# Seven half products for eight in the last two blocks of a fused attention and MLP kernel

**Profiler page.** How to read it: one execution, slowest core, us unless ns; L and a number is a source line. 1 busy time by engine, 2 the same in 40 slices (tenths; PEclk the granted TensorE clock), 3 DMA queues, 4 the chain that set the end, 5 groups by cost and what they waited for, 6 DMA issues and landing times.

```text
span 491.7 us, 10850 instructions
## 1 busy us (share of the span) xinstructions
PE 478.7 (97%) x4380; PEld 429.9 (87%) x4380; DVE 237.5 (48%) x495; ACT 201.6 (41%) x434; POOL 112.5 (23%) x188
## 2 busy tenths in 40 slices
PE   8688999999999999999999999999999999999997
PEld 7578898989989988999889889898998898999995
DVE  4847888454653644544635345435355253222220
ACT  3668476654633424525514444244355151211111
POOL 4788714323203303023022022022020110000000
PEclk9979999999999999999999999999999999999999
DMA  7994075133330230530300301101112000100001
GB/s 260 296 367 138 1 257 170 49 88 95 112 110 18 91 109 1 173 105 6 109 24 33 122 1 55 58 1 57 67 55 57 23 0 2 65 0 1 0 1 64
DMA packets 23729, 39.89 MB, mean 81 GB/s; under 512 B 2688, under 2 KB 12160, under 8 KB 23680
## 3 DMA queue, kind: packets, MB, share of 16 engines
q1 hardware_dynamic: 23680, 39.21, 25.1%
HBM read 34.48 MB, written 4.72 MB: 80 GB/s over the span
## 4 chain that ended last, share of the span: by engine, by line
PE 91%; DMA 3%; SPq 2%; DVE 1%; issue 1%; ACT 1%; POOL 1%; DVEq 0%; POOLq 0%
PE banks L731 40%; PE banks L716 39%; PE banks L666 2%; PE banks L647 2%; PE banks L586 2%; DMA v_win<-in_v_win 2%; PE banks L685 2%; PE banks L619 1%; PE banks L629 1%; PE banks L601 1%; SPq L334 1%; DMA w_out_raw<-in_w_out 1%; ACT w_in_high L1130 1%; POOL prob_pool L482 0%; POOL prob L474 0%
## 5 line engine op out<-in xcount | busy, mean ns | idle before, releaser
L716 PE MATMUL banks<-x_high,w_in_high 128*128 128x384 f32 x384 | 130.7, 340 | 1.8 <-DVE g_low L948 1.5
L946 DVE CAST g_high<-banks 128x384 fp32r<-128x384 f32 x96 | 53.3, 555 | 162.7 <-PE banks L731 121.3
L716 PE MATMUL banks<-x_high,w_in_low 128*128 128x384 f32 x384 | 129.4, 337 | 0.0
L716 PE MATMUL banks<-x_low,w_in_high 128*128 128x384 f32 x384 | 128.8, 335 | 0.0
L1139 ACT ACTIVATE banks<-banks 128x384 f32<-128x384 f32 x96 | 45.4, 476 | 194.2 <-PE banks L716 194.0
L731 PE MATMUL banks<-w_out_high,g_high 128*128 128x512 f32 x288 | 115.1, 400 | 0.0
L731 PE MATMUL banks<-w_out_high,g_low 128*128 128x512 f32 x288 | 113.4, 394 | 0.0
L731 PE MATMUL banks<-w_out_low,g_high 128*128 128x512 f32 x288 | 113.1, 393 | 0.0
L474 POOL TENSOR_TENSOR prob<-prob,small 128x432 f32<-128x432 f32 x24 | 22.7, 944 | 253.7 <-DVE small L907 253.7
L716 PEld LDWEIGHTS banks<-x_high,w_in_high 128*128 128x128 f32 x384 | 72.1, 188 | 5.9 <-DVE g_low L948 2.2
L716 PEld LDWEIGHTS banks<-x_low,w_in_high 128*128 128x128 f32 x384 | 72.1, 188 | 2.8
(11 more groups left out here) (72 smaller groups left out, 489.3 us busy)
## 6 DMA issues: line engine op xcount, KB each, us to landing
v_win<-in_v_win SPq DMA_DIRECT2D x24, 256.0 KB, 3.3
v_in<-in_v SPq DMA_DIRECT2D x32, 168.0 KB, 4.3
k_t<-in_k SPq DMA_DIRECT2D x16, 290.0 KB, 3.7
q_t<-in_q SPq DMA_DIRECT2D x24, 192.0 KB, 3.9
out<-stage SPq DMA_DIRECT2D x17, 256.0 KB, 2.1
k_win<-in_k_win SPq DMA_DIRECT2D x20, 216.0 KB, 4.0
w_out_raw<-in_w_out SPq DMA_DIRECT2D x16, 256.0 KB, 5.0
w_in_raw<-in_w_in SPq DMA_DIRECT2D x16, 256.0 KB, 10.0
```

The costliest lines, as they stand in the source:

```text
L716: last = nc.tensor.matmul(hidden[:, g % HB, 0:TB], w, x[:, k, cols], start=(k == 0 and i == 0), stop=(k == KT - 1 and i == 2))
L946: nc.vector.tensor_copy(g_high[:, g % GB], x).then_inc(g_rounded, 1)
```

**Starting point.**

| | us |
|---|---|
| time, median of 3 runs | 492.64 (492.59 to 493.41) |
| span of the profiled execution | 491.7 |
| TensorE busy (4380 matmuls) | 478.7 |
| VectorE busy | 237.5 |
| ScalarE busy | 201.6 |
| GpSimd busy | 112.5 |

**Task.**

```python
# q, k, v: (4, 8, 576, 64)
q_d, k_d, v_d = means over groups of 4 rows of q, k, v
out_d = softmax(q_d @ k_d.T / 8) @ v_d
scores = where(|i - j| < 4, q @ k.T / 8, -1e9)
x = repeat(out_d, 4) + softmax(scores) @ v        # -> (2304, 512)
h = x @ w_in                                      # (2304, 512) @ (512, 2048)
g = h * tanh(log1p(exp(min(h, 20))))              # "Mish"
out = g @ w_out                                   # (2304, 2048) @ (2048, 512)
```

**Patch.** Blocks 0 to 3 (PLAIN is 4) keep the first product as it is. For blocks 4 and 5 together the product of weights (tiles f and f + 8, feature halves 0 and 1) with x (token blocks 4 and 5, feature halves 0 and 1) is done by a 2 x 2 Strassen scheme in Winograd's form: 7 products of 2 feature pieces each make the four hidden tiles, for 8 before. GpSimd forms the sums S1 to S4 of the weights per group q and their low parts, VectorE the sums T1 to T4 of x and the sums after the products, and ScalarE copies partial sums out of PSUM. Block 4's second product runs between the half products; block 5's hidden tiles wait in SBUF (g_later) and its second product follows at the end. All the attention now has to be done by the end of block 3, one unit every 5.8 half slots, with its exponentials and transposes at other places of that cycle. In each slot the split of g comes behind both half slots' attention work in VectorE's list. Unit 12, the first of block 3 (EARLY), is kept in fp32 and split at the start of block 2, when its place in the ring of x is free; outputs have more staging tiles. The sums' buffers lie over w_in's place, the attention's buffers and the ring of x. w_in itself is loaded again in groups for the last two blocks.

```diff
@@ -56,8 +56,10 @@
 GB = 3
 EARLY_OUT = 3
 SOONER = 3
-TO_EXPS = 3
-TO_TURNS = 6
+PLAIN = BLOCKS - 2
+QUADS = FT // 2
+SLOTS = 3
+SIDE = KT // 2 * P
 
 EXP_TABLES = "natural_log_exp_and_others"
...
@@ -87,13 +89,39 @@
 
 def half_slot(n):
 
-    return 2 * FT * (n // HP - 1) + 8 * (n % HP) - SOONER
-
-
-SCORES_AT = {half_slot(n): n for n in range(2 * HP + 1, UNITS)}
-OUTPUTS_AT = {half_slot(n + 1): n for n in range(2 * HP, UNITS)}
-EXPS_AT = {(half_slot(n) + TO_EXPS) // 2: n for n in range(2 * HP, UNITS)}
-TURNS_AT = {half_slot(n) + TO_TURNS: n for n in range(2 * HP, UNITS)}
+    return 2 * FT - SOONER if n <= 2 * HP else 2 * FT + 5 + 29 * (n - 2 * HP - 1) // 5
+
+
+STEADY = range(2 * HP, UNITS)
+SCORES_AT = {half_slot(n): n for n in STEADY[1:]}
+OUTPUTS_AT = {half_slot(n + 1): n for n in STEADY}
+EXPS_AT = {max(half_slot(n) + 1, 2 * FT): n for n in STEADY}
+INVERSES_AT = {max(half_slot(n) + 2, 2 * FT): n for n in STEADY}
+TURNS_AT = {half_slot(n + 1) - (2 if n == 2 * HP else 1): n for n in STEADY}
+
+EARLY = 3 * HP
+KEPT = (EARLY,) + tuple(range(PLAIN * HP, UNITS))
+EARLY_AT = 2 * FT * 2
+
+A11, A12, A21, A22, S1, S2, S3, S4 = range(8)
+B11, B21, T1, T2, T3, T4, B22 = range(7)
+PRODUCTS = ((A11, B11, 0), (A12, B21, 1), (S2, T2, 0), (S3, T3, 2), (S1, T1, 0), (S4, B22, 0), (A22, T4, 2))
+FIRSTS = (0, 1, 3)
+
+
+def plain_done(f):
+
+    return FT * (PLAIN - 1) + f + 1
+
+
+def operand_free(t):
+
+    return plain_done((4 * 4 * SIDE * 2 + (t + 1) * 4 * 2 * TB - 1) // (4 * KT * P))
+
+
+def w_out_tile(j, f):
+
+    return f if j < PLAIN else f // 2 + QUADS * (f % 2)
 
...
+                def load_sides(q):
+                    if q == 0:
+                        sp.wait_ge(hidden_ready, plain_done(3))
+                    elif q < SLOTS:
+                        sp.wait_ge(x_rounded, UNITS)
+                    else:
+                        sp.wait_ge(product_ready, 7 * (q - SLOTS + 1))
+                    for half in range(2):
+                        sp.dma_start(sides_raw[q % SLOTS][:, 2 * half:2 * half + 2].rearrange("p s c -> p (s c)"),
+                                     w_in_l[q + QUADS * half]).then_inc(sides_loaded[q % SLOTS], 16)
+
...
+                load_sides(1)
+                load_sides(2)
+                store(PLAIN - 1)
+                for q in range(SLOTS, QUADS):
+                    load_sides(q)
...
+                def sum_sides(q):
+                    x = sides_raw[q % SLOTS]
+                    pool.wait_ge(sides_loaded[q % SLOTS], 32 * (q // SLOTS + 1))
+                    nc.gpsimd.tensor_tensor(x[:, S1], x[:, A21], x[:, A22], ALU.add).then_inc(sides_summed, 1)
+                    nc.gpsimd.tensor_tensor(x[:, S3], x[:, A11], x[:, A21], ALU.subtract).then_inc(sides_summed, 1)
+                    pool.wait_ge(sides_summed, 4 * q + 2)
+                    nc.gpsimd.tensor_tensor(x[:, S2], x[:, S1], x[:, A11], ALU.subtract).then_inc(sides_summed, 1)
+                    pool.wait_ge(sides_summed, 4 * q + 3)
+                    nc.gpsimd.tensor_tensor(x[:, S4], x[:, A12], x[:, S2], ALU.subtract).then_inc(sides_summed, 1)
...
+                def product(q, i):
+                    a, b, bank = PRODUCTS[i]
+                    place = banks[:, bank, 0:TB]
+                    if i == 0:
+                        pe.wait_ge(sides_split, 2 * q + 1)
+                        if q == 0:
+                            out_taken(pe, UNITS)
+                            pe.wait_ge(t_split, 1)
+                        else:
+                            pe.wait_ge(mish_ready, FT * PLAIN + 4 * q - 1)
+                    elif i == 1:
+                        if q == 0:
+                            pe.wait_ge(t_split, 2)
+                        else:
+                            pe.wait_ge(g_split, FT * PLAIN + 2 * q - 1)
+                    elif i == 2:
+                        pe.wait_ge(sides_split, 2 * q + 2)
+                        pe.wait_ge(sum_copied, 3 * q + 1)
+                        if q == 0:
+                            pe.wait_ge(t_split, 5)
+                    elif i == 3:
+                        if q > 0:
+                            pe.wait_ge(c_ready, 3 * q)
+                    elif i == 4:
+                        pe.wait_ge(sum_copied, 3 * q + 2)
+                    elif i == 5:
+                        pe.wait_ge(sum_copied, 3 * q + 3)
+                        if q == 0:
+                            pe.wait_ge(t_split, 6)
+                    else:
+                        pe.wait_ge(c_ready, 3 * q + 2)
+                    for k in range(2):
+                        cols = slice(P * k, P * (k + 1))
+                        high, low = sides_high[q % SLOTS][:, a, cols], sides_low[q % SLOTS][:, a, cols]
+                        for n, (w, x) in enumerate(((high, xt_high), (high, xt_low), (low, xt_high))):
+                            last = nc.tensor.matmul(place, w, x[:, b, k], start=(i in FIRSTS and k == 0 and n == 0),
+                                                    stop=(k == 1 and n == 2),
+                                                    skip_group_check=i not in FIRSTS)
+                    last.then_inc(product_ready, 1)
+
+                for j in range(1, PLAIN):
                     for f in range(FT):
                         g = FT * j + f
                         burst(2 * g)
@@ -833,9 +1023,30 @@
                         burst(2 * g + 1)
                         if f >= LAG:
                             second_product(j, f - LAG)
-                    for f in range(FT - LAG, FT - 1):
-                        second_product(j, f)
-                second_product(BLOCKS - 1, FT - 1)
+                    if j < PLAIN - 1:
+                        for f in range(FT - LAG, FT - 1):
+                            second_product(j, f)
+                second_product(PLAIN - 1, FT - 3)
+                product(0, 0)
+                product(0, 1)
+                second_product(PLAIN - 1, FT - 2)
+                product(0, 2)
+                product(0, 3)
+                product(0, 4)
+                second_product(PLAIN - 1, FT - 1)
+                product(0, 5)
+                product(0, 6)
+                for q in range(1, QUADS):
+                    for i in range(5):
+                        product(q, i)
+                    second_product(PLAIN, 2 * q - 2)
+                    product(q, 5)
+                    product(q, 6)
+                    second_product(PLAIN, 2 * q - 1)
+                second_product(PLAIN, FT - 2)
+                second_product(PLAIN, FT - 1)
+                for f in range(FT):
+                    second_product(BLOCKS - 1, f)
 
             @block.vector
             def _(dve):
...
+                def make_rest(k):
+                    n = PLAIN * HP
+                    dve.wait_ge(x_rounded, n + 7 + k)
+                    dve.wait_ge(hidden_ready, operand_free(T4))
+                    nc.vector.tensor_tensor(xt_raw[:, T3, k], kept(n + 6 + k), kept(n + 4 + k),
+                                            ALU.subtract).then_inc(t_made, 1)
+                    dve.wait_ge(t_made, 3 * k + 2)
...
+                def add_c11(q):
+                    dve.wait_ge(product_ready, 7 * q + 2)
+                    dve.wait_ge(sum_copied, 3 * q + 1)
+                    x = banks[:, 1, 0:TB]
+                    nc.vector.tensor_tensor(x, x, first_sum[:], ALU.add).then_inc(c_ready, 1)
+
+                def add_c22(q):
+                    dve.wait_ge(product_ready, 7 * q + 4)
+                    dve.wait_ge(sum_copied, 3 * q + 3)
+                    nc.vector.tensor_tensor(later(q, 1), banks[:, 2, 0:TB], third_sum[:], ALU.add).then_inc(c_ready, 1)
+
+                def add_c21(q):
+                    dve.wait_ge(product_ready, 7 * q + 7)
+                    dve.wait_ge(sum_copied, 3 * q + 2)
+                    nc.vector.tensor_tensor(c21[:], banks[:, 2, 0:TB], second_sum[:], ALU.add).then_inc(c_ready, 1)
+
+                def split_g(g, x=None, mishes=None):
+                    dve.wait_ge(mish_ready, mishes or g + 1)
                     if g >= GB:
                         j, f = divmod(g - GB, FT)
                         if f == FT - 1:
                             dve.wait_ge(acc_ready, TT * (j + 1))
                         else:
                             dve.wait_ge(g_used, (FT - 1) * j + f + 1)
-                    x = hidden[:, g % HB, 0:TB]
+                    if x is None:
+                        x = hidden[:, g % HB, 0:TB]
...
+                for h in range(2 * FT, 2 * FT * PLAIN):
+                    if h in INVERSES_AT:
+                        band_inverses(INVERSES_AT[h])
+                        pooled_inverses(INVERSES_AT[h])
+                    if h in OUTPUTS_AT:
+                        combine(OUTPUTS_AT[h])
+                    if h in SCORES_AT:
+                        band_maxima(SCORES_AT[h])
+                        pooled_maxima(SCORES_AT[h])
```

(171 more changed lines are left out.)

187 lines of the change are left out of this document (132 added, 55 removed).

**Predicted.** TensorE was taken to bound the kernel where the change acts: 492.6 - 8.4 (saving) + 0.8 (waits under faster attention) + 1.7 (last stage's start and end) = 486.7 us, range 484.3 to 491.5.

**Effect.** The kernel now needs 2.1% more time.

| | before | after |
|---|---|---|
| time, median | 492.62 us (492.13 to 493.41, 4 runs) | 502.84 us (501.24 to 504.86, 4 runs) |
| span of the profiled execution | 491.7 us | 499.2 us |

The changed kernel is slower: 1.0208 of the time before, 95% interval 1.0171 to 1.0245, or about 10 us. The profiled execution was the shortest of the four (501.24 us), and that of the kernel before its longest (493.41 us), so the two traces hold 7.5 us of the 10.

A forecast was written before the change was run, and what follows sets the result against it.

The forecast's parts named there:

- The saving: Blocks 4 and 5: seven half products for eight drop 48 matmuls of 0.175 us each, 8.4 us less.
- Waits under the attention's faster pace: Blocks 1 to 3: engines keep up on average, the attention chain has less slack, some bursts may wait; 0.8 us more.
- The averages: Blocks 1 to 3, of 60 us: VectorE busy about 35 for 29.3, ScalarE about 30 for 24.0.
- The last stage: Blocks 4 and 5: waits likely where the stage begins and at its end, 1.7 us more for both.
- The work of a group: Last stage: a group lasts about 11.5 us, with 4, 6 and 7 us of VectorE, ScalarE and GpSimd work.
- the two at the stage's start: Waits where the last stage begins: T2 to T4 hang on the last attention unit, reloaded weights on its buffers; within 1.7 us.
- The forecast waits at the last sum, Mish and split: Waits at the last stage's end, about 1 us, within the 1.7 us.
- The way named to the other side: Attention chain not fitting: 0.7 us at each of 16 units, 1 us per group; about 503 us; slower 0.10.

The follow-up runs named there:

- the kernel that took 487.5 us: Changed kernel with stores first, three staging tiles and every TensorE gap above 0.4 us treated at its cause; 487.49 us, 0.9897 of before.
- a kernel where that was 4.2 us: Changed kernel with a third staging tile that waits for the store of three tiles before, stores left late; 499.69 us.
- the kernel without the gaps: The kernel that took 487.5 us with the attention's place 256 bytes shorter for 160, so g begins on a multiple of 128 bytes; 484.29 us, 0.9823 of before.

**Why the prediction was wrong.**

The prediction was 486.7 us (faster); measured were 502.84 us for 492.62.

**The main cause.** The changed kernel is slower because TensorE, which before had no gap above 0.15 us after 100 us, now has 12.6 us of gaps and a stretch at half clock, against a saving of about 8.3 us. The largest part is one gap of 4.58 us at 295 us with 6.8 us of half clock behind it. It is made by an order of instructions: the stores of a block's output stand in the DMA queue's list behind a load that waits for the attention's next outputs, ScalarE's third staging copy waits for that store (6.17 us), and with it the attention chain and, at the end of VectorE's list, the split of g. With the stores put ahead of the loads, and nothing else, the kernel took 494.2 us, 8.7 us less. What is left then, 8.6 us of shorter gaps against the saving, keeps it 0.4% behind the kernel before instead of ahead of it. The same orders put into the kernel before make it slower on their own: late stores 518.7 us, a late split of g 503.3 us, for 492.3 us without either. These two also show that the kernel before had little slack there although its trace showed no wait of TensorE.

**The saving: right.** It was put at 48 matmuls of 0.175 us, 8.4 us. With a half product repeated in each of the eight groups, a group took 1.04 us more, which makes 8.3 us.

**Waits under the attention's faster pace: 0.8 us were taken for them; blocks 1 to 3 had 9.7 us of gaps and 1.9 us of clock. This is the step that failed.** It reasoned that VectorE and ScalarE keep up on average and that the chain has only less slack. The averages came true: of 60 us VectorE was forecast to be busy about 35 and ScalarE about 30, and the changed kernel shows (columns: window, length, PE, PEld, DVE, ACT, POOL, PEclk, DMA share, GB/s)

```profile
180.00:240.00 60.00, 57.28 (x590) 51.36 (x583) 32.64 (x71) 29.57 (x63) 15.65 (x29) 1.00 0.28 87
```

so the overlap was what it had wrong: it looked neither at the lists' order in the first slots of a block nor at what the stores wait for. In the first three slots of a block TensorE has only a first product, or with it one second product left over from the block before, so the same number of half slots is less time, and just there ScalarE copies the outputs. The move of the stores and of the split was in the diff; the split's was named in the change's text and not priced. The pace was not tried alone at 5.8 half slots. The kernel before with two of a block's four intervals cut from 8 to 6 half slots took 498.1 us, with gaps of 1.5 and 1.1 us; both came behind waits of ScalarE for a store that stood behind a waiting load (7.1 and 5.3 us), and at two block starts with the same pace and a wait of 1.5 us there was none. So what is shown against the pace is that it leaves no room for a late store, not that an engine is overloaded.

**The last stage: 1.7 us were taken; its gaps are 0.76 + 1.21 + 0.92 = 2.9 us.** The work of a group was judged well (4, 6 and 7 us of VectorE, ScalarE and GpSimd forecast; 4.1, 4.8 and 7.3 measured in 11.5 us). Of the waits, the two at the stage's start were forecast as to place, but not as to cause: the late sums of x and the reloaded weights were named. The sums did hold ScalarE up for 4.5 us, but what TensorE waited for was the order behind that: a copy of a partial sum and a Mish stood behind the rounding of later groups' weights. In the kernel that took 487.5 us those roundings stand behind them, ScalarE still waits 4.5 us for the sums, and both gaps are gone. The third was not forecast: ScalarE's copy of block 4's third tile waited for a store, though that tile's place was free. Its size goes with how long that store takes to land (2.3 us here); in a kernel where that was 4.2 us, the gap 2.7 us and half clock followed, taking the wait away gave 5.5 us. The forecast waits at the last sum, Mish and split did not come.

**The clock: left out of the sum.** One gap of 4.6 us lowered the clock here; in the kernel before with late stores 15.1 us of waits were followed by 23.8 us of half clock, and the time rose by 26 us.

**The way named to the other side** had nearly the right time, 503 us, by a wrong mechanism: waits of 0.7 us at each of 16 units and 1 us in each group. There were seven gaps at three block starts, and within and between the later groups none.

**The account.** In the profiled executions both kernels start block 0's first product at 35.1 us. From there: 12.6 us of gaps + 1.9 us of clock - 8.3 us of saving - 0.2 us for an early gap that was shorter give 6.0 us; the last matmul ends 7.2 us later (495.8 us for 488.6). About 1.2 us are not explained. 0.25 us of them is a gap at 75 us that was longer than before; some of the rest may be slow first matmuls behind gaps, which was not tested by itself, but in the kernel without the gaps the rest is 0.0 us. The timed runs were up to 3.6 us longer than the profiled one, and what they lost beyond it has no trace. With all gaps above 0.4 us treated and g at a multiple of 128 bytes as before, the kernel took 484.3 us for 492.4, 8.1 us faster than before: what the seven half products save arrives nearly in full (8.3 us) once nothing waits.

**What to carry to other kernels.**

A store in an in-order DMA list that stands behind a load with a wait is as late as that load's wait, and whoever needs its staging tile waits too: place stores ahead of waiting loads, and name in a wait only the store whose tile is reused. When a change packs work closer, don't judge it by busy shares of the helping engines; go through the slots in which TensorE has the least work, list what each engine does there in order, and add the half clock that can follow a gap (here gaps from 1.5 us up). After any change of the SBUF layout, compare the step from matmul to matmul (2.4 to 3.2 us of 490 hung on it here).

**What the runs showed of the hardware that was not expected.**

- **The start address of a matmul's operand changes its step.** With g_high and g_low (the operand that is loaded as weights) at a start that is 32 bytes off a multiple of 64 (address 213984), the second product's matmuls (128 x 512, fp32r) followed one another at 0.2340 us in the mean of some 780 steps; at addresses 214144 and 213888, both multiples of 128, at 0.2296 to 0.2297. Over 864 matmuls that is 3.8 us by the steps; the two pairs of kernels with this one difference are 2.4 and 3.2 us apart (496.56 and 494.16, 487.49 and 484.29). The staging tiles moved too, but no matmul reads them, and the operand that streams (w_out) stayed where it was. Which multiple is needed was not tried. The page "SBUF — State Buffer" of the Trainium skill, section "Operand start alignment", treats what starts are legal and says that its runs timed nothing.
- **Half clock follows gaps, not always.** Gaps of 4.58, 2.73 and 2.67 us had 3.4 or 6.8 us of half clock in or behind them, and so had one of 1.79 and one of 1.51 us; others of 2.53, 1.72 and 1.52 us had none.
- **A store's landing varies with its company.** ScalarE's wait for the store of a block's first staging tile was between 1.5 and 8.1 us, and where the stores were issued right behind the copies 1.5 to 3.6 us. From issue to landing a store of 256 KB took 2.0 to 2.3 us at the end of each kernel, with no load beside it, 2.9 us in the changed kernel behind three loads that were issued in the 2.2 us before it, and 5.3 us in the kernel before with the faster pace, behind three loads in 1.3 us. In block 4 of the changed kernel and its variants no load runs; in nine of ten traces one packet of 16 KB of the profile's instruction queue (q8) runs beside the stores, and one or more of them took 3.6 to 4.4 us; in the tenth there is no such packet, and they took 2.0 to 2.1 us. That the packet delays them is inferred from this, not tested. The Trainium skill's page "DMA: Bandwidth & Descriptors", section "Anatomy of one DMA — SWDGE (gpsimd) path", puts most of a fixed cost of about 2 us down to the target memory's receipt. These stores go by another queue (hardware_dynamic), and their packets do not show it: the store issued at 427.97 us in the kernel before had its first packet 0.84 us later, the end of its last packet at 1.65 us and its landing 0.35 us behind that.
- **The start scatters by itself.** The gap near 40 us, in code that no experiment touched, ended between 37.97 and 42.34 us in the profiled executions, with early stretches of half clock at different places. A change of 1 us in total time can't be judged by a single span; the gaps can.
